# A fused attention, routing and two-layer kernel: expert 0 takes its x from TensorE instead of from DRAM

**Profiler page.** One profiled execution on the slowest core, in us unless ns is written; L12 is line 12 of the kernel. 1 busy time (PEld: TensorE's weight loads), 2 busy tenths in 40 slices (PEclk: granted clock), 3 DMA queues, 4 the chain that ended last, 5 costly groups with the idle time before them and its releaser, 6 DMA issues.

```text
span 801.2 us, 15628 instructions
## 1 busy us (share of the span) xinstructions
PE 747.6 (93%) x5417; PEld 697.3 (87%) x5417; DVE 657.6 (82%) x1664; ACT 491.5 (61%) x890; POOL 359.7 (45%) x531
## 2 busy tenths in 40 slices
PE   5899999999999999837999999999899999999997
PEld 4788899898888888737999999999879988989996
DVE  3999999999999999825667667666659998898885
ACT  6677676666677876433454445444547877677673
POOL 4646565545468784240000000000049868767764
PEclk8799999999999999967999999999999999999999
DMA  9740000600000203022567685776911002000001
GB/s 193 172 151 14 1 16 1 224 15 2 14 2 15 107 2 106 1 121 57 211 167 234 179 258 189 214 188 187 269 41 40 0 1 80 1 1 27 13 1 39
DMA packets 61978, 71.20 MB, mean 89 GB/s; under 512 B 21969, under 2 KB 41937, under 8 KB 61906
## 3 DMA queue, kind: packets, MB, share of 16 engines
q1 hardware_dynamic: 60466, 65.57, 28.2%
q0 software_dynamic: 1440, 4.72, 1.7%
HBM read 56.12 MB, written 14.16 MB: 88 GB/s over the span
## 4 chain that ended last, share of the span: by engine, by line
PE 58%; DVE 25%; issue 5%; DMA 5%; ACT 3%; POOL 2%; SPq 1%; DVEq 0%; ACTq 0%; POOLq 0%
PE bank L1416 16%; PE bank L1417 15%; PE bank L1418 15%; DVE best L750 8%; DVE pairs L752 6%; PE bank L1317 3%; DVE best L771 3%; DVE pairs L733 3%; DVE pairs L769 3%; PE bank L1293 2%; PE bank L1283 2%; DMA slots_out<-y_blocks 2%; DMA slot_rows<-slots_in 2%; DVE joined L780 1%; PE bank L1269 1%
## 5 line engine op out<-in xcount | busy, mean ns | idle before, releaser
L968 DVE RECIPROCAL r<-c 128x384 f32<-128x384 f32 x48 | 122.5, 2551 | 20.7 <-POOL c L689 19.9
L1039 ACT ACTIVATE probsT<-bank 96x768 f32<-96x768 f32 x72 | 58.2, 808 | 95.5 <-PE bank L1300 95.5
L750 DVE MAX8 best<-pairs 128x8 f32<-128x288 f32 x288 | 115.7, 443 | 0.0
L678 POOL DMA_INDIRECT x_rows<-slots_out,slot_index x9 | 11.2, 1239 | 225.8 <-DMA slots_out<-y_blocks 224.3
L1317 PE MATMUL bank<-v_rows,probsT 96*128 96x65 f32 (+1 forms) x960 | 106.6, 264 | 3.6 <-ACT probsT L1039 3.4
L1317 PEld LDWEIGHTS bank<-v_rows,probsT 96*128 96x128 f32 (+1 forms) x960 | 102.5, 181 | 8.0 <-ACT probsT L1039 6.6
L897 DVE TENSOR_TENSOR wl<-raw,wh 128x1024 fp32r<-128x1024 f32 x72 | 87.1, 1216 | 19.2 <-ACT wh L1133 18.9
L752 DVE MATCH_REPLACE8 pairs<-best,pairs 128x288 f32<-128x288 f32 x216 | 94.5, 442 | 0.0
L1147 ACT ACTIVATE hTh<-bank 128x288 fp32r<-128x288 f32 x64 | 26.4, 413 | 103.4 <-PE bank L1418 103.4
L1416 PE MATMUL bank<-xTh,wh 128*128 128x288 f32 x256 | 76.7, 299 | 13.0 <-DVE xTl L909 13.0
L588 POOL TENSOR_TENSOR pairs<-scores 128x288 int32<-128x288 int32 x72 | 57.6, 800 | 66.4 <-ACT scores L1025 66.1
(11 more groups left out here) (140 smaller groups left out, 2155.1 us busy)
## 6 DMA issues: line engine op xcount, KB each, us to landing
raw<-in_moe_w SPq DMA_DIRECT2D x16, 2048.0 KB, 9.1
slots_in<-zeros SPq DMA_DIRECT2D x18, 256.0 KB
slot_rows<-slots_in SPq DMA_DIRECT2D x32, 144.0 KB, 8.8
slots_out<-y_blocks SPq DMA_DIRECT2D x32, 144.0 KB, 8.1
raw<-in_moe_w_in SPq DMA_DIRECT2D x8, 512.0 KB, 8.0
v_rows<-in_v SPq DMA_DIRECT2D x16, 144.0 KB, 5.0
out_rows<-out_rows SPq DMA_DIRECT2D x9, 256.0 KB, 2.3
q_rows<-in_q SPq DMA_DIRECT2D x8, 256.0 KB, 2.9
```

Source lines behind the costliest of these rows:

```text
L750: ins = nc.vector.max(best, cur)
L968: nc.vector.reciprocal(rS[x][:], cS[x][:]).then_inc(s_d2, 1)
L1039: nc.scalar.activation(pT[x % 2][:], T_ps[0:KP, 0:KJ * P], ACT.Exp, scale=SCALE).then_inc(s_ex, 1)
```

**Timings so far.**

| | us |
|---|---|
| time, median of 3 runs (801.5 to 803.18) | 801.8 |
| the profiled execution's own time | 802.91 |
| its span in the profile | 801.2 |
| PE busy in it (5,417 matmuls) | 747.6 (93%) |
| DVE busy | 657.6 (82%) |
| ACT busy | 491.5 (61%) |
| POOL busy | 359.7 (45%) |

**Computes.**

```python
# attention: B, H, S, D = 2, 8, 576, 64; keep the 32 largest scores of each row
scores = scale * q @ k.T;  keep scores >= the 32nd largest;  attn = softmax;  x = attn @ v
x = x.transpose(0, 2, 1, 3).reshape(1152, 512)
# routing: 8 experts, room for 288 tokens in each
logits = x @ w_gate;  e = argmax(logits);  gate_w = softmax(logits)[e]
pos = how many earlier tokens chose the same expert;  keep = pos < 288
disp[e, pos] = x                     # for the tokens kept
y = relu(disp @ w1) @ w2             # 512 -> 1024 -> 512, in each expert
x = gate_w * y[e, pos] if keep else 0
# last layer
h = x @ w_in;  P, Q polynomials in h and |h|;  out = (P / (Q + 1e-6)) @ w_out
```

**Patch.**

- Expert 0's x no longer comes by way of DRAM. For each tile t a matrix `slot_of_token{t}` of 128 x 288 zeros and ones is made: 1 where token p of tile t sits in slot j of expert 0 (`slot_numbers == before_in_first`, times the first column of `one_hot`). POOL makes those of tiles 0 to 4, DVE those of 5, 6, 7 and 8.
- x times its gate weight is split for each tile: ACT makes `x_high{t}` (`x_high_part`), DVE `x_low{t}` (`low`). `first_x` on PE multiplies high and low parts by the choices, into four PSUM banks, tiles in the order 0 to 6, 8, 7: eight matmuls for each of nine tiles. ACT and DVE split the sums into `xTh` and `xTl` of expert 0.
- The scatter stays for the other experts. `gated` runs on ACT after the low part of the tile; `load_rows(0)` is gone, and SP still waits for all nine scatters ahead of `load_rows(1)`. ACT's first `hTh` waits for the first three.
- Since this x stands in its natural order of columns, w1 of expert 0 is loaded in the layout of `w_in` (four transfers in place of one, at 141 us of the span).
- Expert 0 turns and splits the next x one step later (`x_step(first)`: 4, then 3).
- The last steps of attention stand in another order: step 71 uses the banks `S_ps`, all turning comes first, then the counts, then three `times_v`. The counts of earlier tiles are summed by DVE in three additions, so that PE makes them in two matmuls, not nine. The last tile's logits are read by DVE from PSUM.

```diff
+        def turned(x):
+            return S_ps if x == NH - 1 else T_ps
...
-            sp.wait_ge(s_sd, 16 * NT)
-            load_rows(0)
+            sp.wait_ge(s_sd[0], 16 * FIRST_OUT)
+            sp.wait_ge(s_sd[1], 16 * (NT - FIRST_OUT))
...
+            for t in range(CHOSEN_BY_POOL):
+                nc.gpsimd.tensor_scalar(chosen[t][:], slot_no[:], c0[:, t:t + 1], oh[:, t * E:t * E + 1].bitcast(F32),
+                                        ALU.is_equal, ALU.mult).then_inc(s_chp, 1)
...
+            def low(t):
+                dve.wait_ge(s_xi, t + 1)
+                nc.vector.scalar_tensor_tensor(x_lo[t][:], xa[:, t * DM:(t + 1) * DM], gw[:, t:t + 1],
+                                               x_hi[t][:].bitcast(F32), ALU.mult, ALU.subtract).then_inc(s_xo, 1)
...
+            gate_weights(0)
+            last_x(0)
+            before_in_first(0)
+            dve.sem_inc(s_c0, 1)
+            slot_numbers(0)
+            low(0)
+            last_x(1)
+            for t in range(1, 5):
+                low(t)
...
+            low(5)
+            gate_weights(1)
+            for t in (5, 6, 7):
+                choice(t)
+            before_in_first(1)
+            choice(LAST)
+            low(6)
+            low(LAST)
+            low(7)
+            slot_numbers(1)
...
-            for i in range(NH + 1):
+            for i in range(NH):
                 slot(i)
+            short_of(NH - 2)
+            short_of(NH - 1)
             gate_exp(0)
-            slot(NH + 1)
-            gated(0)
+            exps(NH - 2)
+            exps(NH - 1)
+            act.wait_ge(s_gw, 1)
+            for t in range(LAST - 1):
+                x_high_part(t)
             x_turned(LAST)
-            logits_out(LAST)
-
+            x_high_part(LAST - 1)
             gate_exp(1)
-            gated(1)
+            for t in (0, 1):
+                gated(t)
+            act.wait_ge(s_gw, 2)
+            x_high_part(LAST)
+            for t in range(2, NT):
+                gated(t)
...
+            def first_x(t, ds):
+                n_ = min((t + 1) * P, CAP) if t else CAP
...
+                for part in range(2):
...
+                    for d in ds:
...
+                        last = nc.tensor.matmul(bank(X0_BANK[d])[:, 0:n_], (x_hi, x_lo)[part][t][:, d * P:(d + 1) * P],
+                                                chosen[t][:, 0:n_], start=(t == X0_ORDER[0] and part == 0), stop=ends)
...
-            for i in range(NH + 2):
+            for i in range(NH):
                 slot(i)
+            for x in (NH - 2, NH - 1):
+                turn_scores(x)
+                less_max(x)
+                drop(x)
             tokens_before_most()
-            times_v(NH - 1)
+            for x in (NH - 3, NH - 2, NH - 1):
+                times_v(x)
+            first_x(0, range(DC - 1))
             turn_x(LAST)
+            first_x(0, range(DC - 1, DC))
+            first_x(1, range(DC))
             logits(LAST)
+            for t in X0_ORDER[2:4]:
+                first_x(t, range(DC))
             tokens_before_last()
+            for t in X0_ORDER[4:]:
+                first_x(t, range(DC))
```

More of the change, by code:

```diff
@@ L54 @@
 NQ = 4
+FIRST_OUT = 3
 def fused(nc, q, k, v, w_gate, w1, w2, w_in, w_out, a, b, out):
@@ L823, in link @@
                 dve.wait_ge(s_gc, chain[0])
[L825 to L863, removed]
             def last_x(half):
@@ L881, in last_x, with by_e @@
                 ins.then_inc(s_xn, 1)
[L883 to L888, removed]
-            nc.vector.tensor_scalar(ab[:, 6:8], ab[:, 4:6], -1.0, None, ALU.mult).then_inc(s_ab, 1)
-            dve.wait_ge(s_ab, 33)
-            nc.vector.tensor_tensor(ab[:, 6:8], ab[:, 6:8], ab[:, 4:6], ALU.max).then_inc(s_ab, 1)
+            def by_e(t, part):
+                lo, n_ = GATED[part][0], len(GATED[part])
+                return t[:, lo * E:(lo + n_) * E].rearrange("p (t e) -> p t e", t=n_)
@@ new lines, in _ @@
+            dve.wait_ge(s_sum0, 3)
+            dve.wait_ge(s_oh, 1)
+            W = LAST * E
+            link(nc.vector.tensor_tensor(oh2[:, 2 * E:2 * E + W], ohz[:, E:E + W].bitcast(F32), ohz[:, 0:W].bitcast(F32), ALU.add))
+            link(nc.vector.tensor_tensor(oh4[:, 5 * E:5 * E + W], oh2[:, 2 * E:2 * E + W], oh2[:, 0:W], ALU.add))
+            with nc.allow_low_precision("counts are whole numbers"):
+                nc.vector.tensor_tensor(ohb[:], oh4[:, 4 * E:4 * E + NT * E], oh4[:, 0:NT * E], ALU.add).then_inc(s_os, 1)
@@ L934, in expert @@
                     low_piece(e * 8 + f, 2 * (1 - odd) + f // NQ, f // NQ, f % NQ)
-                    if X0 - 1 <= f < X0 - 1 + DC and not last:
-                        x_turned(e + 1, f - X0 + 1)
-                    if X0 <= f < X0 + DC and not last:
-                        x_low(e + 1, 1 - odd, f - X0)
+                    d = f - x_step(first)
+                    if 0 <= d + 1 < DC and not last:
+                        x_turned(e + 1, d + 1)
+                    if 0 <= d < DC and not last:
+                        x_low(e + 1, 1 - odd, d)
             for e in (0, 1):
@@ L1150, in expert @@
                     if f % NQ == 0:
-                        act.wait_ge(s_raw[f // NQ], e * 16 + (16 * (DC + 1) if last and f < NQ else 32))
+                        act.wait_ge(s_raw[f // NQ], e * 16 + 32 + (16 * (DC - 1) * (1 + last) if f < NQ else 0))
                     high_piece(2 * (1 - odd) + f // NQ, f // NQ, f % NQ)
-                    if X0 <= f < X0 + DC and not last:
-                        x_high(e + 1, 1 - odd, f - X0)
+                    d = f - x_step(first)
+                    if 0 <= d < DC and not last:
+                        x_high(e + 1, 1 - odd, d)
             for e in (0, 1):
@@ L1345, in tokens_before_most @@
             def tokens_before_most():
-                pe.wait_ge(s_oh, 1)
+                pe.wait_ge(s_os, 1)
                 pe.wait_ge(s_const, 4)
-                pe.wait_ge(s_sc, NH)
-                nc.tensor.matmul(bank(0)[:, 0:LAST * E], tri[:], oh[:, 0:LAST * E], start=True, stop=False)
-                for t in range(LAST - 1):
-                    c = t + 1
-                    last = nc.tensor.matmul(bank(0)[:, c * E:LAST * E].rearrange("p (a e) -> p a e", e=E), ones[:],
-                                            oh[:, t * E:(t + 1) * E].unsqueeze(1).to_broadcast([P, LAST - c, E]),
-                                            start=False, stop=(t == LAST - 2))
@@ L1356, in tokens_before_most @@
-                last.then_inc(s_po, 1)
-                pe.wait_ge(s_os, 1)
-                nc.tensor.matmul(bank(1)[:, LAST * E:NT * E], ones[:], ohs[:], start=True, stop=False)
+                pe.wait_ge(s_ex, NH - 1)
+                nc.tensor.matmul(bank(COUNTS)[:, 0:NT * E], ones[:], ohb[:], start=True, stop=False)
+                nc.tensor.matmul(bank(COUNTS)[:, 0:LAST * E], tri[:], oh[:, 0:LAST * E], start=False, stop=True
+                                 ).then_inc(s_po, 1)
             def tokens_before_last():
```

165 lines of the change are left out of this document (135 added, 30 removed).

**Outcome.** Run time went down by 1.3%.

| | before | after |
|---|---|---|
| median, us (4 runs each, same chip) | 802.49 (801.5 to 803.77) | 791.69 (790.56 to 792.7) |
| ratio after / before | | 0.9872 [0.9852, 0.9892] |
| repeated on another chip (9 and 5 runs) | 802.03 | 790.12, ratio 0.9853 [0.9833, 0.9873] |
| span of the profiled execution | 801.2 | 789.1 |
| PE busy | 747.6 | 750.9 |

The change takes 10.8 us off the median. The end of attention comes at a somewhat different time in each execution: tile 7's logits start at 331.35 to 335.38 us over all the traces here, of the kernel before, the changed one and the variants alike. So I measure from such marks inside each trace, not from its start. In the profiled execution after, that mark is 333.43, 0.87 earlier than before; a time of the prediction has to be moved by 0.87 before it is held against these rows.

A forecast was written before the change was run, and what follows sets the result against it. PE was taken as the bound, idling 346.5 to 365.6 us while expert 0's x went through DRAM. Joint 9.3 plus clock 1.9 minus seam 0.2 gives 11.0 us off 801.8: 790.8, range 788 to 795.5.

The forecast's parts named there:

- The joint: From the end of attention to expert 0: first expert matmul at 356.3 us, 9.3 us earlier.
- The clock: Expert 0's first 19 matmuls take 0.135 us each, not 0.235, if PE is kept busy before them: 1.9 us saved.
- The rearranged end of attention: Heads 70 and 71 turned first, then counts, then three `times_v`: the last ends at 343.5 us, before at 345.19.
- Choices on POOL: POOL's five `slot_of_token` matrices for `first_x`: 0.9 us each, between 0.52 and 1.17; even 1.8 each would cost nothing.
- Low parts on DVE: Each tile's 128 x 512 `low` ahead of `first_x`: 0.69 us, about 0.62 in a stream.
- The scatters: Nine on POOL, 349.0 to 360.3 us, 1.0 each and 0.3 between; wait for expert 1's rows covered by 1.4.
- free 3.6 us: In expert 0: lateness of expert 1's rows, up to 3.6 us, that would cost nothing.
- The seam: Between experts 0 and 1: the later split of expert 1's x costs 0.2 us.
- the clock falls inside the joint: PE's clock drops during waits near 344 to 346.4 us: total 793.6, or 799.2 if it stays down; chance 0.14.
- DVE bounds the joint: Before expert 0, DVE's low parts at 0.9 us and choices at 0.44, or hand-overs, set the pace: 792.6; chance 0.13.
- No change: Something else, such as the first weights, already held expert 0; chance 0.02.
- POOL's scatters are held up beside a busy DVE: DVE's choices and low parts hold the scatters 5.3 us later, 1.7 over the slack: 792.5; chance 0.06.

The follow-up runs named there:

- a1: Changed kernel without the 36 low-part matmuls of `first_x`; one run, 791.24 us, first `times_v` to first expert matmul 16.61 us against 16.71.
- a8: a1 with ACT's weighting of tiles 7 and 8 also moved behind expert 0's split; one run, 787.03 us, first `times_v` to first expert matmul 15.66 us.
- b1: Kernel before, with 44 unread matmuls on PE while it waits for DRAM; median 800.46 us against 803.06, ratio 0.9976.
- b2: Kernel before, with only PE's end of attention rearranged as in the change, its nine counting matmuls kept; median 799.15 us, ratio 0.9959.
- b3: Kernel before, with the rearranged end of attention and the 44 filler matmuls together; median 797.79 us against 802.03, ratio 0.9939.
- a3: Changed kernel with three dummy choices on POOL before the real five; one run, 791.15 us, first `times_v` to first expert matmul 16.70 us.
- a6: Changed kernel with the choices of tiles 3 and 4 moved from POOL to DVE; median 791.22 us, ratio 0.9856 to the kernel before.
- a4: Changed kernel with five POOL fills delaying the scatters; one run, 791.53 us, first `times_v` to first expert matmul 18.05 us.
- a9: Changed kernel with expert 1's x turned and split one step earlier in expert 0 (step 3, not 4); one run, 792.43 us.
- a5: Changed kernel with twelve POOL fills delaying the scatters; median 796.14 us against 802.66 for the kernel before, ratio 0.9924.

**Why the prediction was right, and where its terms were off.**

Forecast 790.8, measured 791.69 and 790.12. Its mechanism holds: the hole was the way through DRAM, and nothing of like length took its place. That the sum came out so close is in part luck: the joint and the clock gave 0.7 us more than forecast, and waits behind the joint took 0.7 more.

- **The joint, 9.3.** Measured 9.8. Moved by the 0.87, the prediction had the last `first_x` end at 354.2 and ACT at 353.8; they ended at 354.23 and 353.83. The first expert matmul was to come at 355.4 and came at 354.98. The step that was off lies between: the prediction let ACT's split wait for the last `first_x`, but it needs the first bank only, which was complete 0.38 earlier. From there to the expert matmul it took 1.13, where the rows had given 0.89 (0.4 + 0.35 + 0.14, which from 355.1 is 356.0 and not the 355.9 written) and the prediction some 0.3 more. That PE and ACT end together was foreseen as 355.1 against 354.7, and a1 and a8 show it: less work for PE alone gives 0.1 us, less for both 1.05. DVE is the third: in a8 ACT's split came 1.28 earlier, and DVE let 0.95 of that through.
- **The clock, 1.9.** Measured 2.1 in b1, with the clock as the only thing changed. The prediction counted the 19 matmuls of its row, and the slow stretch ran a little further: the first 24 took 5.37 and 3.27.
- **The rearranged end of attention.** The prediction had the last `times_v` end 1.7 earlier and gave the rest of the joint no price of its own; in b2 mark to first is 2.1 less, and b3 shows that this adds to the clock's.
- **Choices on POOL, 0.9 with bounds 0.52 and 1.17.** Too low: 1.33 alone, beyond my upper bound, and up to 2.20 beside DVE. Scaled by columns, the row of 128 x 128 with one constant gave 1.17 at most; the instruction with two scalars from memory took more, and why stays open. It cost nothing: up to 1.8 each was free by the working, they averaged 1.57, and a3 and a6 leave the joint as it was. A choice on DVE took 0.41 to 0.44, not 0.3, and was covered too.
- **Low parts on DVE, 0.69.** 0.73 to 0.75, 0.905 at most.
- **The scatters, 1.0 each, last end 360.3, rows covered by 1.4.** Mis-sized: they average 1.17, the first began 0.85 late, and the last ended at 361.9, 2.5 us later than forecast on the moved scale. The 1.4 of cover became DVE's wait of 0.62. Of the free 3.6 us the other part, 2.2 of waiting on DVE, was on the safe side: 2.2 in a4 was free, and of 3.91 in a9 all but 1.04. The 3.6 did not hold for the scatters as a whole: ACT's first `hTh` wants three of them and has less room. The prediction named this wait, at 355.6 against 357.9, but left these 2.3 out of the 3.6; a4 and a5 show that it bites first, and the room is about 1.2: in a4 the third scatter was 2.49 later against the first expert matmul, and `hTh` 1.29.
- **The seam, 0.2.** Measured 0.3, and 0.6 in expert 2, which was not foreseen. First to filler thus gave 1.2 (2.1 - 0.3 - 0.6) rather than 1.7.

Of its signs, two failed: the choices were to take 0.5 to 1.2, and the last scatter was to come by 361, with 361.9 (362.8 on the prediction's scale) as its end.

Of the rivals, "the clock falls inside the joint" is out for both traces of the changed kernel, 1.00 in every stretch, but not as a thing that happens: a4 has it, in code that is the same up to there, and its 0.8 on the logits is the rival's own 0.85. The rest of its price, 1.9 on the experts, didn't come, since the clock was back by then. "DVE bounds the joint" is out for the changed kernel, by the 1.0 us that DVE has to spare. "No change" is out: the chain ahead of the first expert matmul holds the split, not the weights. "POOL's scatters are held up beside a busy DVE" was right in its mechanism and too large in its price: 1.4 us in all (nine scatters took 10.5 of issue, 9.1 before), not 5.3. The hold reaches the choices too: two of five, the ones that began while a low part was under way, took 2.20 and 1.67 instead of 1.33, and a low part 0.905 instead of 0.74, while a6, in which none begins so, shows neither. The Trainium skill, "SBUF — State Buffer", section "Who interferes with whom", says that a DVE instruction with two SBUF inputs contends with a GpSimd instruction that reads SBUF; a low part and a choice are such a pair. The trace agrees for these two, and not for the second choice, which had a whole low part inside it (341.35 to 342.10) and took 1.32, the low part 0.75.

What carries over: when one engine's hole is closed, price what stands on each of the others up to the same moment, because the next bound may be two of them at once, and relieving one alone then gives nothing. A transfer that moves later has several waits on it; its slack is the least of them, not that of the largest consumer. And a wait that costs a dense PE its clock is worth more than its length: here 2.1 us on top of the hole, which matmuls without a use get back without touching the cause.

**What the runs showed of the hardware.**

- A two-scalar `tensor_scalar` of 128 x 288 takes 1.32 to 1.38 us on POOL and 0.41 to 0.44 on DVE where nothing holds it. POOL's two-input instruction of the same size takes 0.80, so it is not the number of elements that sets its price.
- An indirect scatter's issue on POOL takes 0.97 us, and more if it begins while DVE is at an fp32 instruction with both inputs in SBUF. What it takes more is close to what was left of that instruction, less 0.1: 0.94 with 1.06 left (a1), 0.76 with 0.88 and 0.33 with 0.46 (the changed kernel), 0.14 with 0.27 (a5). One in which such an instruction began took 0.97. Both stand in a1, POOL's scatters and DVE's low parts of weights:

```profile
357.98 1.91 POOL L720 DMA_INDIRECT slots_in<-x_all,slot_index  x1 [0.30 <-issue]
360.19 0.97 POOL L720 DMA_INDIRECT slots_in<-x_all,slot_index  x1 [0.30 <-issue]
357.82 1.22 DVE L989 TENSOR_TENSOR wl<-raw,wh 128x1024 fp32r<-128x1024 f32 x1 [0.49 <-ACT wh L1245]
360.54 1.23 DVE L989 TENSOR_TENSOR wl<-raw,wh 128x1024 fp32r<-128x1024 f32 x1 [0.49 <-ACT wh L1245]
```

- The same holds for POOL's choices: 1.67 with 0.47 of a low part left, 1.32 with a low part that began inside.
- POOL's fills, which read nothing, took 0.53 each beside the low parts: not held (a5). But DVE's choices, a `tensor_scalar` from SBUF to SBUF, took 0.65 to 0.71 beside fills that had begun before them.
- PE's clock fell to 0.50 after a wait of 3.04 us that followed another of 0.54 (a1), 1.1 us after PE had begun again, and was at 1.00 after one of 2.14 that followed 0.53 (a8). It also fell about 4 us after the first `times_v` in three traces of ten, with PE busy 4.50 of the 4.50 us before (a4); why in these three and not in the rest stays open. After a wait of 3.77 it averaged 0.85 and 0.81 over the next two stretches of 5 us (a5).
